# Attention numerators multiplied in PSUM by VectorE instead of copied out by ScalarE, with all engines' calls in a new order

### Which function is being tuned?

```python
def _attn_ref(q, k, v, S1, S2):
    def phi(x):
        a = np.einsum('rd,bhsd->bhsr', S1, x)
        b = np.einsum('rd,bhsd->bhsr', S2, x)
        return np.einsum('bhsi,bhsj->bhsij', a, b).reshape(*x.shape[:-1], r * r)
    q_p, k_p = (phi(q), phi(k))
    kv = np.einsum('bhsf,bhsd->bhfd', k_p, v)
    z = np.sum(k_p, axis=2)
    num = np.einsum('bhsf,bhfd->bhsd', q_p, kv)
    den = np.einsum('bhsf,bhf->bhs', q_p, z)[..., None] + 1e-06
    return (num / den).astype(np.float32)

def _moe_ref(x, w_ch1, w_ch2):
    mixed = np.real(np.fft.fft(np.fft.fft(x, axis=1), axis=2))
    u = x + mixed
    un = (u - mean(u)) / np.sqrt(var(u) + 1e-06)
    return u + np.maximum(un @ w_ch1, 0.0) @ w_ch2

def _moe2_ref(x, w_in, w_spatial, b_spatial, w_out):
    h = np.maximum(x @ w_in, 0.0)
    u, v = h[..., :512], h[..., 512:]
    v_n = (v - mean(v)) / np.sqrt(var(v) + 1e-06)
    v_s = np.einsum('ts,bsd->btd', w_spatial, v_n) + b_spatial[None, :, None]
    return (u * v_s) @ w_out
```

### What was edited?

`num_copy` is gone. `divide` reads the numerators from PSUM, in two operations of 64 rows (one for each bank), multiplies them by the inverted denominators and writes the result to SBUF. Where TensorE waited for the numerators' copies (`num_copied`) before it wrote to those banks again, it now waits for the products (`x_done`). The calls of all engines and some loads stand in a new order. On TensorE 241 `spatial` calls in place of 249 stand among the reordered lines of the diff; they cover the same work. On GpSimd the rests of the spatial weights 6 and 7 now come ahead of the first `v_rest`.

```diff
-            def num_copy(b, c):
-
-                i = b * NC + c
-                t0, tn = CHUNKS[c]
-                act.wait_ge(nd_done, i + 1)
-                act.activation(stream(b)[0:64, t0:t0 + tn], nd(b, c, 0)[0:64, 0:tn], ACT.Copy)
-                act.activation(stream(b)[64:P, t0:t0 + tn], nd(b, c, 1)[64:P, 0:tn], ACT.Copy).then_inc(num_copied, 1)
...
             def divide(b, c):
 
-                i = b * NC + c
                 t0, tn = CHUNKS[c]
-                x = stream(b)[:, t0:t0 + tn]
-                dve.wait_ge(num_copied, i + 1)
-                nc.vector.tensor_tensor(x, x, early(b).rden[:, c, 0:tn], ALU.mult).then_inc(x_done, 1)
+                for p in range(PAIRS):
+                    r = slice(64 * p, 64 * p + 64)
+                    last = nc.vector.tensor_tensor(stream(b)[r, t0:t0 + tn], nd(b, c, p)[r, 0:tn],
+                                                   early(b).rden[r, c, 0:tn], ALU.mult)
+                last.then_inc(x_done, 1)
...
                     if b == 1:
-                        pe.wait_ge(num_copied, 2)
+                        pe.wait_ge(x_done, 2)
                         pe.wait_ge(phiq_done, NC * PAIRS)
...
                     done = b * NC + (c if b else c - 1)
                     pe.wait_ge(den_copied, done)
-                    pe.wait_ge(num_copied, done)
+                    pe.wait_ge(x_done, done)
...
                 pe.wait_ge(den_copied, 2)
-                pe.wait_ge(num_copied, 2)
+                pe.wait_ge(x_done, 2)
                 pe.wait_ge(stat_tables, 1)
```

The new order in two places, ScalarE's first calls and GpSimd's around the first `v_rest`:

```diff
             query(0, 1, 1)
-            tables_round()
+            den_copy(0, 0)
             query(0, 2, 0)
             query(0, 2, 1)
-            den_copy(0, 0)
-            num_copy(0, 0)
+            tables_round()
             ab_round(1, 0)
             den_copy(0, 1)
+            query(1, 0, 0)
             den_copy(0, 2)
-            num_copy(0, 1)
-            num_copy(0, 2)
...
             w_rest_of(5, 2)
+            w_rest_of(6, 0)
+            w_rest_of(6, 1)
+            w_rest_of(6, 2)
+            x2_rest(0, 1)
+            w_rest_of(7, 0)
+            w_rest_of(7, 1)
+            w_rest_of(7, 2)
             v_rest(0, 0)
```

More of the change, by code:

```diff
@@ L2118, in _ @@
             up(0, 2, 3)
+            dft_over_s(1, 0, 0)
+            down(0, 2, 0)
+            dft_over_s(1, 1, 0)
             v_half(0, 3)
+            down(0, 2, 1)
             down(0, 2, 2)
             down(0, 2, 3)
+            center_u(1, 0)
+            center_u(1, 1)
+            spatial(0, 0, 1, 0, 1)
+            spatial(0, 0, 3, 0, 1)
             spatial(0, 0, 0, 0, 1)
-            center_u(1, 0)
+            variance(1, 0)
+            v_half(0, 4)
+            center_u(1, 2)
             spatial(0, 0, 2, 0, 1)
-            center_u(1, 1)
-            spatial(0, 0, 3, 0, 1)
-            spatial(0, 0, 1, 0, 1)
-            variance(1, 0)
-            center_u(1, 2)
-            v_half(0, 4)
             spatial(0, 0, 0, 1, 2)
@@ L2161, in _ @@
             spatial(0, 0, 2, 5, 6)
             down(1, 1, 0)
+            up(1, 1, 2)
+            down(1, 1, 1)
+            spatial(0, 0, 0, 4, 5)
+            spatial(0, 0, 1, 3, 4)
             up(1, 1, 3)
-            spatial(0, 0, 1, 4, 5)
-            down(1, 1, 1)
-            spatial(0, 0, 3, 3, 4)
+            up(1, 2, 0)
             down(1, 1, 2)
-            up(1, 2, 0)
             spatial(0, 0, 3, 4, 6)
             spatial(0, 0, 0, 5, 6)
+            spatial(0, 0, 1, 4, 5)
+            gate_u(0, 0, 0)
@@ L2204, in _ @@
+            kv(2, 0)
+            query(2, 0, 0)
+            spatial(0, 1, 1, 4, 5)
             gate_u(0, 1, 0)
-            spatial(0, 1, 1, 1, 3)
-            kv(2, 0)
-            spatial(0, 1, 0, 4, 5)
-            gate_u(0, 1, 1)
-            query(2, 0, 0)
             kv(2, 1)
             query(2, 0, 1)
-            spatial(0, 1, 1, 3, 4)
-            spatial(0, 1, 0, 5, 6)
-            spatial(0, 1, 1, 4, 5)
+            spatial(0, 1, 1, 5, 6)
+            spatial(0, 1, 0, 5, 7)
+            numden(2, 0)
@@ L2275, in _ @@
-            spatial(0, 2, 3, 0, 1)
             v_half(1, 0)
             v_half(1, 1)
+            spatial(0, 2, 3, 0, 1)
             center_u(2, 1)
+            spatial(0, 2, 2, 3, 4)
             variance(2, 0)
-            spatial(0, 2, 2, 4, 8)
             spatial(0, 2, 3, 1, 2)
+            spatial(0, 2, 2, 4, 6)
             v_half(1, 2)
+            spatial(0, 2, 3, 2, 3)
+            spatial(0, 2, 2, 6, 7)
+            project(0, 2, 0)
             variance(2, 1)
-            spatial(0, 2, 3, 2, 4)
+            v_half(1, 3)
@@ L2296, in _ @@
-            spatial(1, 0, 3, 0, 1)
-            v_half(1, 5)
-            up(2, 0, 1)
-            project(0, 2, 2)
+            v_half(1, 5)
+            spatial(1, 0, 2, 0, 2)
+            variance(2, 2)
+            project(0, 2, 1)
+            spatial(0, 2, 3, 6, 7)
+            up(2, 0, 1)
+            spatial(0, 2, 3, 7, 8)
+            project(0, 2, 2)
+            spatial(0, 2, 3, 8, 9)
+            spatial(1, 0, 0, 0, 1)
+            spatial(1, 0, 3, 1, 2)
+            spatial(1, 0, 1, 0, 1)
@@ L2334, in _ @@
             down(2, 1, 2)
             up(2, 2, 0)
+            spatial(1, 0, 0, 4, 5)
             down(2, 1, 3)
-            spatial(1, 0, 0, 5, 7)
+            spatial(1, 0, 0, 5, 6)
+            gate_u(1, 0, 0)
             up(2, 2, 1)
+            spatial(1, 0, 1, 6, 8)
+            up(2, 2, 2)
+            up(2, 2, 3)
+            down(2, 2, 0)
+            spatial(1, 0, 0, 6, 7)
             spatial(1, 0, 3, 6, 7)
-            up(2, 2, 2)
-            down(2, 2, 0)
-            up(2, 2, 3)
@@ L2356, in _ @@
-            spatial(1, 1, 0, 0, 2)
+            spatial(1, 0, 2, 5, 7)
+            spatial(1, 1, 0, 0, 1)
+            spatial(1, 1, 1, 0, 1)
+            spatial(1, 0, 2, 7, 9)
             spatial(1, 0, 3, 8, 9)
             project(1, 0, 0)
+            gate_u(1, 1, 0)
             project(1, 0, 1)
+            spatial(1, 1, 1, 1, 2)
+            spatial(1, 1, 0, 1, 2)
             keys(3, 0)
             keys(3, 1)
+            spatial(1, 1, 0, 2, 3)
             ab(3, 0)
-            spatial(1, 1, 0, 2, 3)
@@ L2374, in _ @@
-            project(1, 0, 3)
-            spatial(1, 1, 0, 5, 6)
+            kv(3, 0)
+            gate_u(1, 1, 2)
+            spatial(1, 1, 0, 7, 9)
             spatial(1, 1, 1, 4, 5)
-            spatial(1, 1, 0, 6, 7)
+            kv(3, 1)
+            spatial(1, 1, 1, 5, 6)
             ab(3, 1)
-            spatial(1, 1, 0, 7, 9)
-            kv(3, 0)
-            kv(3, 1)
-            gate_u(1, 1, 2)
-            spatial(1, 1, 1, 5, 7)
+            project(1, 1, 0)
             numden(3, 0)
@@ L2396, in _ @@
             numden(3, 1)
-            spatial(1, 1, 3, 3, 4)
             query(3, 2, 0)
-            gate_u(1, 1, 3)
-            spatial(1, 1, 2, 4, 5)
-            spatial(1, 1, 3, 4, 6)
-            spatial(1, 1, 2, 5, 6)
+            spatial(1, 1, 3, 3, 5)
+            spatial(1, 1, 2, 4, 7)
             query(3, 2, 1)
-            spatial(1, 1, 2, 6, 9)
+            spatial(1, 1, 2, 7, 9)
+            spatial(1, 1, 3, 5, 7)
+            spatial(1, 2, 0, 0, 1)
+            spatial(1, 1, 3, 7, 8)
@@ L2417, in _ @@
             dft_over_d(3, 2)
-            spatial(1, 2, 1, 0, 2)
+            spatial(1, 2, 1, 0, 3)
             dft_over_s(3, 0, 1)
@@ L2468, in _ @@
             up(3, 0, 2)
+            down(3, 0, 0)
             up(3, 0, 3)
-            down(3, 0, 0)
+            spatial(2, 0, 0, 0, 1)
             down(3, 0, 1)
-            spatial(2, 0, 1, 0, 1)
+            spatial(2, 0, 3, 2, 3)
+            spatial(2, 0, 0, 1, 2)
             v_half(2, 6)
+            spatial(2, 0, 2, 2, 3)
+            spatial(2, 0, 0, 2, 3)
             down(3, 0, 2)
             up(3, 1, 0)
+            v_half(2, 7)
+            down(3, 0, 3)
             up(3, 1, 1)
-            spatial(2, 0, 0, 2, 3)
@@ L2492, in _ @@
             up(3, 2, 1)
             down(3, 1, 3)
-            spatial(2, 0, 0, 3, 4)
-            spatial(2, 0, 1, 3, 5)
-            spatial(2, 0, 0, 4, 6)
+            spatial(2, 0, 0, 4, 5)
+            spatial(2, 0, 2, 3, 4)
+            spatial(2, 0, 1, 3, 6)
+            gate_u(2, 0, 0)
+            spatial(2, 0, 2, 4, 5)
             up(3, 2, 2)
-            spatial(2, 0, 1, 5, 6)
-            gate_u(2, 0, 0)
+            spatial(2, 0, 0, 5, 6)
+            spatial(2, 0, 2, 5, 6)
+            down(3, 2, 0)
@@ L2510, in _ @@
-            spatial(2, 0, 0, 8, 9)
+            spatial(2, 0, 1, 7, 8)
+            down(3, 2, 3)
             gate_u(2, 0, 1)
+            spatial(2, 0, 1, 8, 9)
+            spatial(2, 0, 3, 5, 7)
+            spatial(2, 1, 0, 0, 1)
             gate_u(2, 0, 2)
-            down(3, 2, 3)
-            spatial(2, 0, 2, 6, 7)
-            spatial(2, 0, 1, 7, 9)
+            spatial(2, 1, 1, 0, 3)
             spatial(2, 0, 2, 7, 8)
```

(159 more changed lines are left out.)

927 lines of the change are left out of this document (412 added, 515 removed).

### Where does the old version spend its time?

One profiled execution on the slowest core, in us unless ns is written; L12 is line 12 of the kernel. 1 busy time (PEld: TensorE's weight loads), 2 busy tenths in 40 slices (PEclk: granted clock), 3 DMA queues, 4 the chain that ended last, 5 costly groups with the idle time before them and its releaser, 6 DMA issues.

```text
span 444.9 us, 6707 instructions
## 1 busy us (share of the span) xinstructions
PE 434.5 (98%) x2519; PEld 405.8 (91%) x2519; DVE 218.4 (49%) x484; ACT 205.8 (46%) x457; POOL 158.3 (36%) x161
## 2 busy tenths in 40 slices
PE   7989999999999999999999999999999999999997
PEld 6677787889999999999999999999999999999996
DVE  3667788967533635865433455465621026611101
ACT  4585965875325534653432541754413235532211
POOL 3046705984212103841410120852413225442120
PEclk9999999999999999999999999999999999999999
DMA  8933401020400000000210000000000000000000
GB/s 259 275 140 102 126 27 50 1 52 2 158 0 19 1 0 18 1 18 0 83 75 19 0 2 0 18 20 3 0 1 19 1 18 0 1 16 2 18 1 32
DMA packets 7851, 17.58 MB, mean 40 GB/s; under 512 B 751, under 2 KB 4079, under 8 KB 7729
## 3 DMA queue, kind: packets, MB, share of 16 engines
q1 hardware_dynamic: 7820, 17.16, 12.1%
HBM read 14.93 MB, written 2.23 MB: 39 GB/s over the span
## 4 chain that ended last, share of the span: by engine, by line
PE 85%; POOL 5%; ACT 2%; issue 2%; DMA 2%; DVE 2%; SPq 0%; POOLq 0%; DVEq 0%; ACTq 0%
PE spatial L1727 50%; PE hidden L1727 18%; PE front L1727 17%; POOL v_lo L436 2%; DMA late<-expand 1%; DMA stage<-wT 1%; POOL u_lo L394 1%; POOL w_lo L380 1%; POOL sq_lo L402 1%; POOL x_lo L424 0%; POOL g_lo L415 0%; DVE stream L1343 0%; DVE stream L1339 0%; ACT expand_r L797 0%; ACT v_hi L755 0%
## 5 line engine op out<-in xcount | busy, mean ns | idle before, releaser
L1727 PE MATMUL spatial<-w_hi,v_hi 128*128 128x352 f32 (+1 forms) x384 | 128.6, 335 | 1.3 <-POOL v_lo L436 1.3
L1727 PE MATMUL spatial<-w_hi,v_lo 128*128 128x352 f32 (+1 forms) x384 | 125.7, 327 | 0.0
L1727 PE MATMUL spatial<-w_lo,v_hi 128*128 128x352 f32 (+1 forms) x384 | 125.6, 327 | 0.0
L415 POOL TENSOR_TENSOR g_lo<-late,g_hi 128x352 fp32r<-128x352 f32 (+1 forms) x47 | 45.4, 971 | 162.1 <-ACT g_hi L767 161.9
L1727 PEld LDWEIGHTS spatial<-w_hi,v_hi 128*128 128x128 f32 x384 | 72.1, 188 | 4.0 <-issue 2.0
L1427 DVE TENSOR_TENSOR late<-spatial,late 128x352 f32<-128x352 f32 (+1 forms) x47 | 25.0, 535 | 102.1 <-PE spatial L1727 64.8
L1727 PEld LDWEIGHTS spatial<-w_lo,v_hi 128*128 128x128 f32 x384 | 72.2, 188 | 1.4
L1727 PEld LDWEIGHTS spatial<-w_hi,v_lo 128*128 128x128 f32 x384 | 72.1, 188 | 0.0
L436 POOL TENSOR_TENSOR v_lo<-vn,v_hi 128x512 fp32r<-128x512 f32 x32 | 42.2, 1326 | 54.2 <-ACT v_hi L755 54.2
L776 ACT ACTIVATE late<-hidden 128x352 f32<-128x352 f32 (+1 forms) x40 | 18.6, 465 | 55.6 <-PE hidden L1727 38.4
L767 ACT ACTIVATE g_hi<-late 128x352 fp32r<-128x352 f32 (+1 forms) x47 | 23.2, 502 | 38.2 <-DVE late L1427 38.2
(11 more groups left out here) (221 smaller groups left out, 873.9 us busy)
## 6 DMA issues: line engine op xcount, KB each, us to landing
stage<-wT SPq DMA_DIRECT2D x8, 544.0 KB, 3.7
v_sb<-vN SPq DMA_DIRECT2D x4, 576.0 KB, 6.2
stream<-qT SPq DMA_DIRECT2D x3, 544.0 KB, 6.8
out<-o_sb SPq DMA_DIRECT2D x8, 176.0 KB, 1.8
ds_sb<-dft_s SPq DMA_DIRECT2D x1, 1164.5 KB
early<-kT SPq DMA_DIRECT2D x2, 576.0 KB, 3.8
out<-o_sb SPq DMA_DIRECT2D x4, 192.0 KB, 1.9
early_next<-kT SPq DMA_DIRECT2D x1, 576.0 KB, 7.4
```

Source lines behind the costliest of these rows:

```text
L415: pool.tensor_tensor(g_part[1][:, i % 2, 0:tn], gT[:, i % 2, 0:tn], g_part[0][:, i % 2, 0:tn].bitcast(F32), ALU.subtract).then_inc(g_split, 1)
L1727: return nc.tensor.matmul(out, lhsT, rhs, start=start, stop=stop)
```

### How fast was the old version?

| | before |
|---|---|
| median of 3 runs (lowest, highest) | 446.66 us (446.57 to 447.36) |
| profiled execution: its time, its span | 446.73 us, 444.9 us |
| TensorE matmuls busy | 434.5 us (98%), 2519 instructions |
| VectorE busy | 218.4 us (49%), 484 instructions |
| ScalarE busy | 205.8 us (46%), 457 instructions |
| GpSimd busy | 158.3 us (36%), 161 instructions |
| TensorE granted clock | 1.00 (2.4 GHz) throughout |

### What did the forecast say?

TensorE was taken to bound the kernel, busy 434.5 of 444.9 us, with room only early. Of 3.2 us of named TensorE waits some 1.2 would come back: 446.66 - 1.2 = 445.4 us, range 443.0 to 448.4.

### What happened to the run time?

Change in run time: +2.7%.

The changed kernel takes 459.54 us (median; 457.82 to 460.51) against 446.66 us, a ratio of 1.0266 (95% interval 1.0243 to 1.0289). It is 12.9 us slower by these medians and outside the predicted range; with its fourth run counted, the kernel before has a median of 447.01 us. The profiled execution took 458.67 us, with a span of 456.9 us against 444.9.

The account below looks back on a forecast made before the run.

Parts of the forecast that it names:

- TensorE bounds the kernel from 130 us on: From 130 to 430 us TensorE has no idle time, so the change shows nothing there unless it opens a new wait.
- ScalarE loses some 11 us, VectorE gains some 6: 24 ScalarE copies removed, 12 VectorE operations net added, each estimated at 0.5 us; none of it TensorE time.
- The strongest other side: From 22 to 90 us, half of 3 us added VectorE work reaches TensorE: about 448.2 us; slower by over 0.2%: 0.29.
- A bank is held about 1.3 us longer: Denominators' copies, inversion and two multiplications replace four copies before a bank's release; a batch's last numerators come about 0.5 us later.
- copying the denominators sooner cancels this: In batch 0 the new order copies the denominators about 1 us sooner, taken to cancel the longer bank hold.
- 1.2 us of named waits come back: TensorE's waits on numerators' copies (1.4 and 0.5 us) and v's low parts (1.3): of 3.2 us, some 1.2 back.

### Why was the prediction wrong?

I forecast 445.4 us and the kernel took 459.54. **The main cause is the new order of the calls in the stage ahead of the first spatial matmul** (the first that applies a spatial weight tile to v). That matmul starts 12.8 us later (89.54 instead of 76.73 us), while the rest of the kernel takes as long as before (367.4 against 368.2 us). Two runs tie it to the order: with the new order kept and the ScalarE copies put back, the kernel took 462.75 us, so the order loses as much without the product; with the product in PSUM kept and the calls of that stage nearly in the old order, it took 452.86 us. That gives back 6.7 of the 12.9 us; what the other 6 come from is open. ((b, c) is chunk c of batch b, counted from 0.)

- *TensorE bounds the kernel from 130 us on, so only the early part can change.* Right: 0.8 us of difference lie behind the first spatial matmul, and that in the kernel's favour.
- *ScalarE loses some 11 us, VectorE gains some 6, none of it TensorE's.* Right in kind: -8.8 and +7.3 us. Two products of 64 x 384 took 1.12 us where one of 128 x 384 had taken 0.56, and my own terms (24 at 0.5 us less 12 at 0.56) gave 5.3, not 6. But a busy sum that falls or rises by 8 us says little here. The strongest other side, which I took from VectorE's load (448.2 us), isn't what happened: ahead of the first spatial matmul VectorE is busy 60.4 of 89.5 us, a smaller share than before (53.8 of 76.7).
- *A bank is held about 1.3 us longer, and copying the denominators sooner cancels this; 1.2 us of named waits come back.* Here the forecast failed, at both terms, and it put the cost of the new order at nothing without a reason. The denominators of the first chunk were copied 0.6 us sooner (17.75 instead of 18.34 us), but that didn't cancel the longer hold: TensorE's waits for these banks went from 1.9 to 2.3 us, and the named waits fell from 3.2 to 2.5, all by those for v's low part. And copying them sooner has a price, since it put these copies ahead of the queries of (0,2) in ScalarE's list. In the run with the old order of that stage, where this call is moved too, ScalarE's queries come at 18.68 instead of 17.50 us, and TensorE waits 1.21 us for the features of q made from them; with four copies there instead of two it waits 2.36 us; in the kernel before it doesn't wait. In the changed kernel this wait is 1.50 us (TensorE also works on these queries 0.9 us later there, at 17.93 instead of 17.00 us). It stands ahead of the numerators of (0,1), which start 3.3 us later, 2.1 of it idle time.
- *Every other call comes at its old time*, which the forecast took without saying so. In this stage each engine works through a fixed list and waits at the first call that isn't ready, so a call put further ahead holds up all behind it. All of batch 0 follows 2.6 to 2.7 us late. ScalarE's rounding of the last weight tile, now ahead of v's relu, waits 4.92 us for its transfer, and TensorE waits 4.40 us for that relu.
- *Which place costs what.* This isn't settled. The 4.92 us wait looked like the cause, and it wasn't by itself: with that rounding put back behind v the kernel took 459.88 us, since the relu then waits for the sums of batch 1's DFT over s, called directly ahead. With the two weight tiles ahead of it put back too, 459.86; with batch 1's DFT joined instead, 459.23; with both, 457.3. Single waits went, and another engine was late at nearly the same point. Only putting the whole stage back moved the time by more than 2.3 us.
- *The product itself.* With the lists left as they were it costs 23 us (470.2 us): TensorE then waits 16.0 us for products, 7.3 of them where a product stands behind other VectorE work and 8.6 where it stands directly behind its inversion and TensorE comes back to the bank too soon. So the product needs a new order on both engines, and the change gave it one: 2.3 us of such waits. In the new order it is 3.2 us faster than the copies put directly behind the denominators' (459.54 against 462.75 us). With the stage's old order it isn't shown to be slower than the copies (452.86 against 455.12, intervals overlapping).
- *What is left open.* With the stage's old order 6 us remain. In that trace 3.0 us are waits for products and 1.21 us the wait for the features of q, but no run took away either one alone. With the copies freeing the banks this order took 455.12 us, with the banks held until the product 456.46, which can't be told apart, and both carry the longer wait for the features of q. The later calls, in the new order in those kernels, weren't tried in the old order beside a placed product.

The clock added to the idle time. From 80 to 85 us, where TensorE was busy 1.92 us of 5 around the wait of 4.40 us, the granted clock is 0.50, the lower of its two levels (1.2 GHz), and from 85 to 90 it is 0.85; nine matmuls behind the wait took 3.37 us where they had taken 1.96. The Trainium skill (TensorE: Matmul & The Clock Gate, section What's actually happening) says that the array's default state is throttled and that activity releases it, with the same two levels; this trace agrees, with 0.50 behind the wait.

### What carries over to other kernels?

In a stage where every engine works down a fixed list and waits on the others, cost an order by going down each list and asking two things of every moved call: is its input ready at its new place, and what stands behind it? A wait there is paid by all calls behind it, and so is a call that only came sooner: the denominators were copied 0.6 us sooner here, and the queries behind them came later. When an operation takes over the release of a buffer, its place in its engine's list, and the place of the one that writes the buffer next, become part of the release: here 16.0 us of waits in the old order, against 2.3 in the new. And try the order and the operation one at a time, but don't add the two up: each alone was slower here (462.75 and 470.2 us) than both together (459.54). Where a wait is on several semaphores, check the code for which of them it can have been: 1.20 us that the profile put down to a copy were a wait for a product.

### What did the runs show of the hardware?

A VectorE addition of two operands in SBUF (128 x 273) took 2.10 to 2.15 us a pair while GpSimd formed low parts of weights, and 0.79 us where GpSimd had been moved away. The Trainium skill (SBUF — State Buffer, section Who interferes with whom) says that a VectorE instruction with two SBUF inputs contends with a GpSimd instruction that reads SBUF; these two runs agree. So work that GpSimd does off the critical path can cost time on it: TensorE's wait behind these additions was 3.34 us in the one run and 0.65 in the other.

Halving the rows of a VectorE product gained nothing: 0.56 us for 64 x 384, with one operand in PSUM, against 0.56 us for 128 x 384 with both in SBUF.
